# ScalarE's order within a step: the rounding of the activation ahead of the attention slot's copies

## The edit

In ScalarE's part of a step the call that rounds the activation, `high_g`, is moved from behind the attention slot's work to before it. Nothing else is changed: the instructions, their operands and their semaphore waits stay as they are.

```diff
                     if f < FC - 2 or not end:
                         expo(*follow)
+                    if f < FC - 2 or not end:
+                        high_g(*follow[1:])
                     for t, b, s in carried_slots(layer, i, f):
                         slot(i + t, b, s)
-                    if f < FC - 2 or not end:
-                        high_g(*follow[1:])
                     for k in weight_steps(layer, first, last, f):
                         load_later(k)
```

## What the kernel has to compute

```python
for t in range(S):
    cur = np.einsum('bhd,bhe->bhde', u[None] * kt, vt)
    y[:, :, t] = np.einsum('bhd,bhde->bhe', rt, state + cur)
    state = wt[:, :, :, None] * state + np.einsum('bhd,bhe->bhde', kt, vt)
...
h = x @ w_in                                        # both layers
g = np.where(h > 0.0, h, alpha * (np.exp(np.minimum(h, 0.0)) - 1.0))   # layer 0
g = h * (1.0 / (1.0 + np.exp(-h)))                                     # layer 1
x = g @ w_out
```

## Baseline

| | |
|---|---|
| time, median of 3 | 1078.3 us (1074.77 to 1079.42) |
| the profiled execution's own time | 1075.11 us |
| its span | 1073.3 us |
| TensorE (PE) busy | 959.5 us, 89% |
| VectorE (DVE) busy | 621.5 us, 58% |
| ScalarE (ACT) busy | 498.5 us, 46% |
| GpSimd (POOL) busy | 261.1 us, 24% |

### Its profile

How to read it: one execution, slowest core, us unless ns; L and a number is a source line. 1 busy time by engine, 2 the same in 40 slices (tenths; PEclk the granted TensorE clock), 3 DMA queues, 4 the chain that set the end, 5 groups by cost and what they waited for, 6 DMA issues and landing times.

```text
span 1073.3 us, 23672 instructions
## 1 busy us (share of the span) xinstructions
PE 959.5 (89%) x8864; PEld 774.0 (72%) x8864; DVE 621.5 (58%) x1054; ACT 498.5 (46%) x1397; POOL 261.1 (24%) x175
## 2 busy tenths in 40 slices
PE   0254888898989899989999999999999999999998
PEld 0143666676867677777778888888888888888887
DVE  7995777767787678768755333434333343433433
ACT  2154556565556465555665545544233232332322
POOL 8561754616151432325100002242000000000000
PEclk9999889899999899999999999999999999999999
DMA  8325344423334233423250131230101010010000
GB/s 245 94 63 136 88 102 122 99 62 95 89 69 119 40 86 69 121 40 91 63 102 13 35 118 32 93 112 9 51 1 59 0 49 10 0 59 0 30 1 30
DMA packets 63558, 72.30 MB, mean 67 GB/s; under 512 B 31840, under 2 KB 46560, under 8 KB 62048
## 3 DMA queue, kind: packets, MB, share of 16 engines
q1 hardware_dynamic: 49744, 59.40, 20.8%
q10 hardware_dynamic: 13712, 11.50, 3.9%
HBM read 55.93 MB, written 14.94 MB: 66 GB/s over the span
## 4 chain that ended last, share of the span: by engine, by line
PE 76%; DVE 13%; issue 6%; ACT 3%; DMA 2%; SPq 0%; DVEq 0%; ACTq 0%
PE acc_ps L876 12%; PE acc_ps L878 11%; PE acc_ps L880 11%; PE h_ps L858 11%; PE h_ps L860 11%; PE h_ps L859 11%; DVE rkw L485 5%; PE a_ps L792 3%; DVE totals L470 3%; PE y_ps L831 1%; DVE e_rk L483 1%; PE a_ps L802 1%; PE y_ps L836 1%; PE a_ps L785 1%; PE a_ps L816 1%
## 5 line engine op out<-in xcount | busy, mean ns | idle before, releaser
L548 DVE TENSOR_TENSOR g_lo<-h_ps,g_hi 128x512 fp32r<-128x512 f32 x192 | 132.3, 689 | 200.6 <-ACT g_hi L715 200.6
L858 PE MATMUL h_ps<-x_hi,win_hi 128*128 128x512 f32 x576 | 227.2, 394 | 19.8 <-DVE x_lo L528 11.1
L876 PE MATMUL acc_ps<-g_hi,wout_hi 128*128 128x512 f32 x576 | 236.8, 411 | 0.0
L878 PE MATMUL acc_ps<-g_lo,wout_hi 128*128 128x512 f32 x576 | 228.0, 396 | 0.0
L880 PE MATMUL acc_ps<-g_hi,wout_lo 128*128 128x512 f32 x576 | 227.6, 395 | 0.0
L860 PE MATMUL h_ps<-x_hi,win_lo 128*128 128x512 f32 x576 | 225.5, 391 | 0.0
L715 ACT CAST g_hi<-h_ps 128x512 fp32r<-128x512 f32 x192 | 112.7, 587 | 242.5 <-PE acc_ps L880 202.7
L859 PE MATMUL h_ps<-x_lo,win_hi 128*128 128x512 f32 x576 | 225.2, 391 | 0.0
L858 PEld LDWEIGHTS h_ps<-x_hi,win_hi 128*128 128x128 f32 x576 | 109.3, 190 | 47.6 <-issue 14.8
L876 PEld LDWEIGHTS acc_ps<-g_hi,wout_hi 128*128 128x128 f32 x576 | 110.1, 191 | 29.0 <-issue 7.1
L541 DVE TENSOR_TENSOR h_ps<-h_ps,g 128x512 f32<-128x512 f32 x96 | 67.1, 699 | 109.3 <-ACT g L706 109.3
(11 more groups left out here) (84 smaller groups left out, 1031.7 us busy)
## 6 DMA issues: line engine op xcount, KB each, us to landing
rkw<-dt_dram SPq DMA_DIRECT2D x46, 288.0 KB, 5.1
nat<-nat_dram SPq DMA_DIRECT2D x10, 1152.0 KB, 7.6
stage<-wt_dram SPq DMA_DIRECT2D x20, 384.0 KB, 3.4
a_sb<-coef_dram SPq DMA_DIRECT2D x384, 2.0 KB
v_sb<-v_dram SPq DMA_DIRECT2D x24, 192.0 KB, 5.3
stage<-wt_dram ACTq DMA_DIRECT2D x12, 384.0 KB, 4.1
x_dram<-yt ACTq DMA_DIRECT2D x96, 48.0 KB, 1.7
z_dram<-ys SPq DMA_DIRECT2D x6, 768.0 KB, 4.2
```

The source lines that it names most:

```text
L548: nc.vector.tensor_tensor(g_lo[:, f % 2], h_ps[f % 2][:], g_hi[:, f % 2].bitcast(F32), ALU.subtract).then_inc(S["g_lo_ready"], 1)
L858: nc.tensor.matmul(h_ps[f % 2][:], win_hi[:, p, c, cols], x_hi[:, c], start=(c == 0), stop=False)
L876: nc.tensor.matmul(acc_ps[m][:], wout_hi[:, f // 2, f % 2, cols], g_hi[:, f % 2], start=(f == 0), stop=False)
L878: nc.tensor.matmul(acc_ps[m][:], wout_hi[:, f // 2, f % 2, cols], g_lo[:, f % 2], start=False, stop=False)
```

## On the chip

The edit cost 4.8% of the run time.

| | before | changed |
|---|---|---|
| time, median | 1077.9 us (1074.77 to 1079.42, 4 runs) | 1128.95 us (1125.82 to 1132.9, 4 runs) |
| ratio, 95% interval | | 1.0479 (1.0438 to 1.0521) |
| the profiled execution's own time | 1075.11 us | 1132.9 us |
| its span | 1073.3 us | 1131.1 us |
| PE busy | 959.5 us | 962.9 us |

What follows compares the result with a forecast made beforehand. In the 38 pairs of steps with attention slots TensorE was taken to set the pace, with ScalarE partly idle. The time before plus stalls minus absorbed waits, 1078 + 57 - 18, gave 1117 us, range 1098 to 1133 us.

Steps and rivals of the forecast that it cites:

- the rounding's wait for down(f) binds: ScalarE, steps with slots: high_g waits until down(f) stops reading its buffer, today 50.1 us in 30 waits; copies would queue behind.
- A stall of about 1.5 us, 38 times, 57 us: TensorE at keys_values after even slots: copies end near 329.0, needed at 327.41; over 38 pairs 57 us added.
- The 18 us taken off: TensorE's existing waits for VectorE absorb part of the stalls: about 13 us at doublings (9 waits), 5 at remainders.
- odd slots add nothing: ScalarE in odd slots: the yt copy and its two DMA issues just fit before the next exponential; nothing added.
- The way to the other side: If down(f) rarely binds, earlier rounding frees VectorE; TensorE's 24.3 + 6.8 us of waits go, 1047 us; chance faster 0.04.

## Afterwards

### Why the prediction was right, and which of its terms were off

The main cause, shown: moving the rounding ahead puts its wait for down(f), the last user of its buffer, in front of the attention slot's copies on ScalarE. The copies then start behind the end of down(f) and not beside it, and TensorE stalls in the next step, at the first matmul that needs them, in all 38 pairs of steps with slots: 62.9 us in the profiled execution, where the kernel before had no such stall in its list. With four buffers for the rounded activation, so that the wait falls away and the order stays changed, the kernel took 1085.4 us; with that wait alone added to the old order, 1116.2 us; the changed kernel took 1129.0 and the one before 1077.9.

The forecast was 1117 us (1098 to 1133), slower, and 1129.0 us lies inside. Point by point:

- That the rounding's wait for down(f) binds, and that the copies queue behind it: right. ScalarE's idle time for that wait went from 56.0 to 184.9 us over the steps with slots.
- A stall of about 1.5 us, 38 times, 57 us: right in kind and count, a little small. It measured 62.9 / 38 = 1.66 us; the forecast's own times (329.0 - 327.41) give 1.6, which it took as 1.5. The parts: the wait alone, put in front of the copies, makes a pair in which TensorE waits for nothing else 1.15 us longer, and wait and rounding together 1.67. The rest of 0.52 us goes to the rounding: in one pair it starts at 381.76 us and the first copy behind it at 382.25. With 1.4 us of the copies put back in front of the rounding, 0.32 us a stall was left, and the kernel took 1089.1 us.
- The 18 us taken off because TensorE waits for VectorE anyway (for its doublings, which build an even slot's operand rkw, and for the remainders g_lo): the mis-sized term. Waits for doublings fell by 8.2 us and waits for remainders by 0.8, 9.0 together. The step that failed was that a stall ahead of a late VectorE "costs nothing, since VectorE was the late one". ScalarE's queue holds back the next exponential as well as the matmul (they start at 385.24 and 385.31 us in one pair), so VectorE starts its next step later too: over the steps with slots its waits for the exponential grew from 70.3 us in 53 to 143.6 in 61. Four waits on the doublings remain of nine, the longest at 5.9 us where it had been 5.2. That these late starts are why so little was absorbed fits the two lists; no run isolated it.
- That odd slots add nothing: nearly. In odd slots alone the order cost 5.7 us (1083.9 us); on top of the even ones it cost 1.8 (1127.2 against 1129.0), no more than the runs scatter.
- The way to the other side, an earlier rounding that frees VectorE: part of it took place, off the path. VectorE's waits for g_hi fell from 58.2 to 35.3 us over the steps with slots. But of TensorE's 31.1 us of waits for VectorE only 9.0 went, and even with the buffer's wait away the changed order was 7.5 us slower than the old one with the same buffers. The reason of these last 7.5 us was not isolated, and the two traces don't show them: the pairs in which TensorE waits for nothing else take 11.26 us in both, and the changed order's profiled execution was the shortest of its eight.

The Trainium skill's page "Perfetto Trace Analysis", section "Optimization Strategy", says that a gap that repeats over a stretch on the engine that should be saturated can mean too few buffers. This case's traces agree as far as the changed order goes: 38 like gaps of 1.66 us with two buffers, 10 with four. In the old order more buffers gained nothing (1077.87 us): in 23 of the 38 pairs TensorE waited for nothing, and TensorE's waits for the doublings stayed (24.3 us in 9 before, 25.2 in 9 with four buffers). Nor did all waits for down(f) go: 23.7 us of them came up at VectorE's remainder, whose buffer still had two places.

### What to carry to other kernels

On an engine that works in program order a wait belongs to every instruction behind it, so list the waits of what you move and where each ends, not only its run time: here a 0.59 us rounding carried a wait that cost 38 us when it alone was put ahead of the copies. Put the instruction with the latest-ending wait last in the step, or give its buffer more places before moving it; here the second only took back the loss and was no gain. Before counting on an idle time to absorb a delay, look whether the delayed engine also starts the late one: here it did, and 9 us of a forecast 18 were absorbed.

### What the runs showed that was not expected

A stall that the profile puts down to "issue" can be a plain wait for another engine. The first matmul of keys_values (L816) waits for several semaphores, and its 38 stalls are named "issue"; yet it starts 0.1 to 0.2 us after ScalarE's last copy, and the stall grows and shrinks with what stands between the end of down(f) and that copy: 0.32 us with the large copies behind the rounding, 1.16 with all copies behind the wait alone, 1.66 with wait and rounding in front of all copies. Why the profile names no releaser was not looked into.

TensorE's granted clock did not suffer from 38 more stalls of 1.66 us: over the whole run it was 0.982 in the profiled execution before and 0.981 to 0.986 in the four after.
